# Keys first in the prologue, spread loads of expert weights, and another order within a step

### Which function is being tuned?

```python
k_n = k / (np.linalg.norm(k, axis=-1, keepdims=True) + 1e-06)
for t in range(S):
    y[:, :, t] = np.einsum('bhd,bhde->bhe', q[:, :, t], state)
    v_old = np.einsum('bhde,bhd->bhe', state, kt)
    state = state + bt[:, :, :, None] * np.einsum('bhd,bhe->bhde', kt, vt - v_old)
...
logits = x @ phi                      # (3072, 384) @ (384, 32)
d = softmax over tokens; slot_input = d.T @ x
slot_out[e] = np.maximum(slot_input[e] @ w1[e], 0.0) @ w2[e]
x = softmax over slots @ slot_out
h = x @ w_in; g = np.maximum(0.01 * h, h); out = g @ w_out
```

### Which lines change?

- Prologue: the keys of tiles 0 to 4 are turned first, and the Grams of tiles 0 to 3 are made from keys alone. Tiles 4 to 9 follow with keys and queries together; then the queries of tiles 0 to 3 are turned and their scores made. Queries of tiles 5 to 9 and 0 to 3 are loaded by GpSimd. `beta` is loaded in one DMA for each batch element and group of four tiles, and not all at the start. The warming product after each prologue step is gone; two pairs of narrow ones stand at the start and a pair at each of five places around step 0. ScalarE touches its square-root table at the start.
- Steps: PE's order was old values, old outputs, cross terms, new values, join, state change, outputs, turned outputs. It is now old values, cross terms, old outputs, new values, join, state change, turned outputs, outputs. ScalarE copies `x_turn` ahead of `x_all`.
- Weights: `w1` is loaded in pieces of 512 KB, at most about two in one step, from step 14 on. Homes are rearranged so that more of them come free early, and the first expert of `w2` is loaded in the recurrence too.

```diff
-        for g in range(FIRST, NTILE):
+        for t in range(GROUP + 1):
+            turned_keys(FIRST, t)
+            if t:
+                grams(t - 1)
+        turned_queries(FIRST, GROUP)
+        for t in range(GROUP + 1, LEAD + 1):
+            turned_keys(FIRST, t)
+            turned_queries(FIRST, t)
+            grams_and_scores(FIRST, t - 1)
+        for t in range(GROUP):
+            turned_queries(FIRST, t)
+            if t:
+                scores(t - 1)
+        scores(GROUP - 1)
+        keep_warm()
+        cross_terms(-1, 0)
+        keep_warm()
+        join(-1, 0)
+        keep_warm()
+        for g in range(NTILE):
...
             if g > 0:
                 old_values(g)
+            else:
+                new_values(g)
+            if (t := tile(g + 1)) is not None:
+                cross_terms(g, t)
+            if g > 0:
                 old_outputs(g)
-                cross_and_values(g)
...
-            if g >= 0:
-                state_change(g)
-                outputs(g)
-            if (t := tile(g - 1)) is not None:
-                turned_outputs(t)
...
+            state_change(g)
+            if g > 0:
+                turned_outputs(g - 1)
+            outputs(g)
...
-            if g < -1:
-                keep_warm(1, 2 * P)
```

The loads of `w1` on SyncE's queue (`piece(e, f)` is one third of an expert):

```diff
-            if g >= 18:
+            if g >= 14:
                 sp.wait_ge(y_full, g)
-            if g == 18:
-                load_piece(sp, w1_sb[0], w1, 0, 0, w1_loaded[0])
-            if g == 19:
-                for f in range(1, KD):
-                    load_piece(sp, w1_sb[0], w1, 0, f, w1_loaded[0])
-            if g == 20:
-                sp.wait_ge(inv_t_made, NBATCH)
-            if 20 <= g < 23:
-                for f in range(KD):
-                    load_piece(sp, w1_sb[g - 19], w1, g - 19, f, w1_loaded[0])
+            if g in (14, 16, 18):
+                piece(0, (g - 14) // 2)
+            if g in (17, 19, 21):
+                piece(3, (g - 17) // 2)
+            if g in (20, 22, 23):
+                if g == 20:
+                    sp.wait_ge(inv_t_made, NBATCH)
+                    sp.wait_ge(inv_tok_ready, NBATCH)
+                piece(5, (0, 1, 2)[(20, 22, 23).index(g)])
+            if g >= 16:
+                sp.wait_ge(dS_full, g + 1)
+            if g in (16, 18, 20):
+                piece(1, (g - 16) // 2)
+            if g in (17, 19, 21):
+                piece(2, (g - 17) // 2)
+            if g in (22, 23):
+                piece(6, g - 22)
+        sp.wait_ge(bridge_ready, NTILE)
+        for f in range(KD):
+            piece(7, f)
+        piece(6, KD - 1)
         sp.wait_ge(join_full, NTILE)
         sp.wait_ge(early_ready, NTILE)
-        for e in range(5, 8):
-            load_expert(sp, w1_sb[e], w1, e, w1_loaded[1])
+        load_expert(sp, persistent["w2_sb"][0], w2, 0, persistent["w2_loaded"][0])
```

More of the change, by code:

```diff
@@ L85, in attention_phase @@
     region("slot0")
+    lower, lower_halves = square("lower")
+    inv, inv_halves = square("inv")
+    product = sb("product", [P, 2 * SECOND])
+    small = sb("small", [P, 9, C])
+    scaled = sb("scaled", [P, 2, HALF, HALF])
+    region("slot1", "slot1")
     gram = [sb(f"gram{i}", [P, H, GROUP, C]) for i in range(2)]
-    lower, lower_halves = square("lower")
-    product = sb("product", [P, 2 * SECOND])
-    inv, inv_halves = square("inv")
     inv_tok = sb("inv_tok", [P, NSLOT, HALF])
@@ L120, in mt, with nth_query, nth_scores @@
         return (t + 7) % RING_M
+    def nth_query(t):
+        return t if t > LEAD else (t - GROUP) % (LEAD + 1)
+    def nth_scores(t):
+        return t if t >= LEAD else (t - GROUP) % LEAD
     deep = ctx.enter_context(nc.psum_tensor("deep", [P, 4, 512], F32))
@@ L128, in attention_phase @@
     turned = [ctx.enter_context(nc.psum_tensor(f"turned{i}", [P, 512], F32)) for i in range(2)]
-    constants_loaded, beta_loaded, phi_loaded = sem("constants_loaded"), sem("beta_loaded"), sem("phi_loaded")
+    constants_loaded, phi_loaded = sem("constants_loaded"), sem("phi_loaded")
+    beta_loaded = [sem(f"beta_loaded{m}") for m in range(NBATCH)]
     k_loaded = [sem(f"k_loaded{i}") for i in range(RING_K)]
@@ L181, in gram_banks, with score_banks, in_blocks, load_beta @@
         return slice(2, 4) if t < LEAD and t % 2 else slice(0, 2)
-    def gram_and_scores(t, parts):
-        return deep[parts, gram_banks(t), :].rearrange("p r (h n c) -> p r h n c", h=HP, n=2)
+    def score_banks(t):
+        return slice(2, 4) if t < LEAD and nth_scores(t) % 2 else slice(0, 2)
+    def in_blocks(banks, parts):
+        return deep[parts, banks, :].rearrange("p r (h n c) -> p r h n c", h=HP, n=2)
     def load_q(eng, t, loaded):
+        slot = nth_query(t) % RING_Q
         for b in range(B):
             here = q[b].rearrange("h (s t) d -> s t h d", t=C)[t]
-            eng.dma_start(q_raw[part(b), t % RING_Q, :, 0:D], here).then_inc(loaded[t % RING_Q], 16)
-    by_gpsimd = (2, 4, 5, 6, 7, 8)
+            eng.dma_start(q_raw[part(b), slot, :, 0:D], here).then_inc(loaded[slot], 16)
+    by_gpsimd = range(1, LEAD + 1)
     def q_landed(t):
-        ours = [n for n in range(t + 1) if n % RING_Q == t % RING_Q and (n in by_gpsimd) == (t in by_gpsimd)]
-        return (q_early if t in by_gpsimd else q_loaded)[t % RING_Q], 16 * B * len(ours)
+        own = nth_query(t)
+        ours = [n for n in range(own + 1) if n % RING_Q == own % RING_Q and (n in by_gpsimd) == (own in by_gpsimd)]
+        return (q_early if own in by_gpsimd else q_loaded)[own % RING_Q], 16 * B * len(ours)
+    def load_beta(eng, m):
+        for b in range(B):
+            here = beta[b].rearrange("h (m a t) -> m h a t", a=GROUP, t=C)[m]
+            eng.dma_start(beta_s[part(b), m], here).then_inc(beta_loaded[m], 16)
     block = ctx.enter_context(nc.Block())
@@ L214, in _, with piece @@
         w1_sb, w1_loaded = persistent["w1_sb"], persistent["w1_loaded"]
+        def piece(e, f):
+            load_piece(sp, w1_sb[e], w1, e, f, w1_loaded[e // GROUP])
         for g in range(FIRST - 2, NTILE):
@@ L219, in _ @@
                 load(k_raw, RING_K, k, t, D, k_loaded)
-                if t >= LEAD:
+                if t > LEAD:
                     sp.wait_ge(qT_full, t - RING_Q + 1)
@@ L252, in _ @@
         nc.gpsimd.memset(q_raw[:, :, :, D:], 0.0).then_inc(pads_ready, 1)
[L253 to L259, removed]
+        for t in range(GROUP + 1, GROUP + RING_Q):
+            load_q(pool, t, q_early)
         nc.gpsimd.memset(state[:], 0.0).then_inc(state_ready, 2)
@@ L267, in _ @@
         nc.gpsimd.memset(inv, 0.0).then_inc(inv_clear, 1)
-        for t in range(5, LEAD):
-            pool.wait_ge(qT_full, t - RING_Q + 1)
+        for t in (*range(GROUP + RING_Q, LEAD + 1), *range(GROUP)):
+            pool.wait_ge(qT_full, nth_query(t) - RING_Q + 1)
             load_q(pool, t, q_early)
@@ L407, in turned_outputs, with blocks_of_keys @@
             last.then_inc(turn_full, 1)
[L409 to L414, removed]
-            if g >= 0:
-                pe.wait_ge(state_ready, 2 * g + 4)
+        def blocks_of_keys(banks, ring, t, first, end):
             for h, c in both:
@@ L419, in grams_and_scores, with grams, scores @@
                 rows = slice(par * SECOND, par * SECOND + D)
-                last = nc.tensor.matmul(deep[half(c), gram_banks(t).start + par, p * P:(p + 1) * P], kq_t[rows, kt(t), p, half(c)],
-                                        kq_t[rows, kt(t):qt(t) + 1:qt(t) - kt(t), p, half(c)], start=True, stop=True)
-            last.then_inc(g_full, 1)
+                last = nc.tensor.matmul(deep[half(c), banks.start + par, p * P + first:p * P + end], kq_t[rows, kt(t), p, half(c)],
+                                        kq_t[rows, ring, p, half(c)], start=True, stop=True)
+            return last
+        def grams_and_scores(g, t):
+            pe.wait_ge(kT_ready, t + 1)
+            pe.wait_ge(qT_ready, nth_query(t) + 1)
+            if t >= LEAD:
+                pe.wait_ge(m_ready, t)
+                pe.wait_ge(state_ready, 2 * g + 4)
+            elif t < GROUP + 2:
+                pe.wait_ge(g_ready, t - 1)
+            else:
+                pe.wait_ge(m_ready, nth_scores(t) - 1)
+            blocks_of_keys(gram_banks(t), slice(kt(t), qt(t) + 1, qt(t) - kt(t)), t, 0, P).then_inc(g_full, 1)
+        def grams(t):
+            pe.wait_ge(kT_ready, t + 1)
+            if t >= 2:
+                pe.wait_ge(g_ready, t - 1)
+            blocks_of_keys(gram_banks(t), kt(t), t, 0, SECOND).then_inc(g_full, 1)
+        def scores(t):
+            pe.wait_ge(qT_ready, nth_query(t) + 1)
+            pe.wait_ge(m_ready, nth_scores(t) - 1)
+            blocks_of_keys(score_banks(t), qt(t), t, SECOND, P).then_inc(scores_full, 1)
         def turn(dst, ring, slot, full):
@@ L427, in turn, with turned_keys, turned_queries, keep_warm @@
             last.then_inc(full, 1)
[L429 to L434, removed]
+        def turned_keys(g, t):
```

(136 more changed lines are left out.)

17 lines of the change are left out of this document (9 added, 8 removed).

### What does the profiler show before the change?

How to read it: one execution, slowest core, us unless ns; L and a number is a source line. 1 busy time by engine, 2 the same in 40 slices (tenths; PEclk the granted TensorE clock), 3 DMA queues, 4 the chain that set the end, 5 groups by cost and what they waited for, 6 DMA issues and landing times. The chain is left out here.

```text
span 597.7 us, 19275 instructions
## 1 busy us (share of the span) xinstructions
PE 545.3 (91%) x8125; PEld 484.0 (81%) x8125; DVE 337.9 (57%) x621; ACT 265.8 (44%) x580; POOL 137.7 (23%) x203
## 2 busy tenths in 40 slices
PE   7779999999999999969577785999999999999997
PEld 5568999999999888868423333999999999999997
DVE  1697767676468686312344238556565565655653
ACT  2672666554556422311212043445454554544552
POOL 9925344453253544420000040000000000000000
PEclk9895999997999989966776997999999999999999
DMA  9852343554231112644699840001001010000101
GB/s 140 133 86 38 65 70 61 101 129 75 48 63 21 25 31 58 190 152 159 249 376 373 329 168 1 0 1 53 0 16 36 0 53 0 28 24 0 54 1 53
DMA packets 91352, 51.72 MB, mean 87 GB/s; under 512 B 73872, under 2 KB 87440, under 8 KB 90896
## 3 DMA queue, kind: packets, MB, share of 16 engines
q1 hardware_dynamic: 86192, 48.58, 30.5%
q0 software_dynamic: 1280, 1.28, 1.2%
q10 hardware_dynamic: 3808, 0.79, 1.0%
HBM read 45.91 MB, written 4.72 MB: 85 GB/s over the span
## 5 line engine op out<-in xcount | busy, mean ns | idle before, releaser
L1048 PE MATMUL out_ps<-w_hi,g_hi 128*128 128x384 f32 x384 | 129.4, 337 | 1.6 <-DVE g_lo L1096 1.6
L1049 PE MATMUL out_ps<-w_lo,g_hi 128*128 128x384 f32 x384 | 129.6, 338 | 0.0
L1050 PE MATMUL out_ps<-w_hi,g_lo 128*128 128x384 f32 x384 | 128.8, 335 | 0.0
L1091 DVE TENSOR_TENSOR g_full<-leaked,h_ps 128x512 f32<-128x512 f32 x96 | 65.9, 688 | 93.2 <-ACT leaked L1066 92.9
L1066 ACT ACTIVATE leaked<-h_ps 128x512 f32<-128x512 f32 x96 | 57.4, 599 | 113.8 <-PE h_ps L1038 113.8
L662 DVE TENSOR_TENSOR state<-state,deep 64x768 f32<-64x768 f32 x48 | 45.7, 952 | 55.8 <-PE deep L381 55.0
L1049 PEld LDWEIGHTS out_ps<-w_lo,g_hi 128*128 128x128 f32 x384 | 72.5, 189 | 3.8
L1048 PEld LDWEIGHTS out_ps<-w_hi,g_hi 128*128 128x128 f32 x384 | 72.6, 189 | 2.3 <-issue 2.3
L1050 PEld LDWEIGHTS out_ps<-w_hi,g_lo 128*128 128x128 f32 x384 | 72.5, 189 | 0.0
L1096 DVE TENSOR_TENSOR g_lo<-g_full,g_hi 128x512 fp32r<-128x512 f32 x96 | 65.7, 684 | 0.2
L1071 ACT CAST g_hi<-g_full 128x512 fp32r<-128x512 f32 x96 | 58.9, 613 | 0.6 <-DVE g_full L1091 0.5
(11 more groups left out here) (127 smaller groups left out, 852.3 us busy)
## 6 DMA issues: line engine op xcount, KB each, us to landing
w<-in_moe_w_dram SPq DMA_DIRECT2D x11, 1536.0 KB, 13.9
w<-in_moe_w_dram SPq DMA_DIRECT2D x15, 512.0 KB, 5.2
k_raw<-in_k_dram SPq DMA_DIRECT2D x96, 48.0 KB, 2.6
v_raw<-in_v_dram SPq DMA_DIRECT2D x96, 48.0 KB, 2.3
out_dram<-out_sb SPq DMA_DIRECT2D x24, 192.0 KB, 1.9
w_in_sb<-in_moe_w_in_dram SPq DMA_DIRECT2D x1, 3072.0 KB, 11.1
w_out_sb<-in_moe_w_out_dram SPq DMA_DIRECT2D x4, 768.0 KB, 13.6
q_raw<-in_q_dram SPq DMA_DIRECT2D x60, 48.0 KB, 2.3
```

What stands on the lines that cost most here:

```text
L1048: nc.tensor.matmul(out_ps[i][:, 0:DM], hi, w_hi[k // HALF_KF][:, k % HALF_KF, :], start=(k == 0), stop=False)
L1049: nc.tensor.matmul(out_ps[i][:, 0:DM], hi, w_lo[k // HALF_KF][:, k % HALF_KF, :], start=False, stop=False)
L1050: last = nc.tensor.matmul(out_ps[i][:, 0:DM], lo, w_hi[k // HALF_KF][:, k % HALF_KF, :], start=False, stop=(k == KF - 1))
L1091: nc.vector.tensor_tensor(g_full[k % 2][:], leaked[k % 2][:], h_ps[k % SLOTS][:], ALU.max).then_inc(max_done, 1)
```

### What were the times without the change?

| what | value |
|---|---|
| median of 3 runs | 595.88 us |
| the profiled execution | 599.78 us, span in the profile 597.7 us |
| first copy of `u` (step 0) to last (step 23), starts | 50.7 to 285.9 us |
| last copy of the recurrence on ScalarE (`logits_tok`, L566) starts | 293.83 us |
| first product of the feed-forward phase in the chain that ended last | 367.48 us |
| PE busy | 545.3 us (91%) |
| mean granted TensorE clock | 0.926 |
| expert weights, issue to landing | 13.9 us for 1536 KB, 5.2 us for 512 KB (medians) |

### What happened to the run time?

The edit cost 1.4% of the run time.

The changed kernel took 605.42 us (median of 3 runs, 601.60 to 606.85) against 595.88 us; the ratio is 1.0145, with an interval of 1.0089 to 1.0202. It is slower; whether by more than 2%, these three runs leave open. Timed again beside the kernel before it took 614.36 us (6 executions; 598.71 us before; ratio 1.0259, 1.0168 to 1.0349) and 607.55 us (4 executions; 597.78 us before). Executions of one kernel scatter: the kernel before took 589.42 to 609.79 us in 37 executions on three chips. Two of them show with what: 590.46 us at a mean granted clock of 0.945, 608.67 us at 0.910. Ratios leave the slowest executions out, medians are of all.

A forecast was written before the change was run, and what follows sets the result against it. The prediction saw a different limit on waits in each of three stretches: first solve then ScalarE's copies, the turned outputs' copy, queued weights. Sum: 596 - 6 - 5 - 6 = 579 us, range 570 to 591 us.

The forecast's parts named there:

- Prologue, 6 us gained: Before step 0: Grams from keys alone come about 8 us earlier, until ScalarE's copies limit near 36 us; 6 us won.
- Late steps, 5 us gained: Steps with nothing to make ahead: the new order hides PE's 0.69 us starting wait behind the outputs; eight starts, 5 us.
- Full steps, no gain and no loss: Steps before the late ones: PE has no wait for the copy of the turned outputs there, so nothing is won.
- Spread loads, 6 us gained: Around 256 us: spreading queued weight loads removes most of a 4.19 us standstill and half clock's 4.6 us; 6 counted.
- The way named to the other side: Without warming products PE's clock is at half from 20 us, costing some 12 us, and the stall stays: 597 us.

### Why was the prediction wrong?

It forecast 579 us, from three gains on 596 us; the kernel took 605.42 us (614.36 and 607.55 us when timed again). The main cause is PE's idleness in two waits that the change brings, one of 6.21 us in the prologue and one of 3.35 us in step 16, and the stretches at half clock that follow them. Between the two profiled executions, the stretch up to the new values of step 2 lost 11.05 us and steps 15 to 18 lost 10.33 us; steps 19 to 23 won 16.57 us, and the rest lost 1.09 us. The late wait has the clearer proof. With that late wait filled by products that nobody reads, and nothing else touched, steps 17 and 18 took 17.09 us and not 28.37 us, at a clock of 1.00 and not 0.50, and the kernel took 595.04 us where the changed one took 607.55 us on the same chip (medians of four executions each, which overlap).

- **Prologue, 6 us gained: this step failed, in sign.** That turning keys ahead of queries brings the first solve forward was right in kind (the solved matrix was ready at 36.0 us; before, at 42.7 us), if not in size (the last Gram for it was copied 4 us earlier, not 8). The forecast took ScalarE's copies as the next limit and put no wait among them. It overlooked that the copy of tile 8's Gram overwrites tile 0's and so waits for GpSimd's block made of it, and that GpSimd queues the last query first, which now waits for PE's turning. ScalarE waited 4.26 us, PE 6.21 us, and step 0 began 7.55 us later. With that block made first, step 0 began at 50.28 us and not 58.23 us. Half of this, or all of it, was given back in steps 1 and 2: PE then waited 2.32 us for VectorE's change of the state, half clock followed, and the values of step 3 came at 90.74 us, against 94.71, 95.89 and 90.30 us in three profiles of the changed kernel. So the late start of step 0 is explained; how much of it reaches the total stays open.
- **Late steps, 5 us gained: this step failed, and its cost is the best proved.** The wait of 0.69 us at the start of each late step was hidden as forecast, and a late step at full clock takes 7.89 us and not 8.41 us, 0.52 us less. But the same order moves the outputs, and with them ScalarE's square roots, behind the turned outputs, so that VectorE's norms and then the residual come late in the one step that has norms to do and no keys or Grams to hide them: 3.35 us of waiting, then half clock, 10.33 us for steps 15 to 18 in the profiles. Some 1.5 us of the wait come from VectorE itself, which took 4.95 us from the roots to the residual and not 3.49 us. With the roots ahead of the outputs' copy the wait was 1.25 us, and the kernel took 595.04 us (10 executions) against 597.80 us for the kernel before. The forecast looked at the wait that goes and not at what each engine does next in the new order.
- **Full steps, no gain and no loss: put at nothing, and it was a loss.** The steps that still make Grams ahead cost 0.39 us more each, some 4.7 us over steps 3 to 14; with the old order put back, they took 9.56 us again. The profiles hide it, as the kernel before had one step of 14.44 us at half clock there. Products of two tile shapes now alternate where like shapes stood together; that this is why the order costs time is argued, as no run changed the shapes alone. This agrees with the Trainium skill, "TensorEngine Tiling (Array Packing)", section "Key Properties", by which a change of tiling mode drains TensorE.
- **Spread loads, 6 us gained: the cause stays open.** This was to come from a standstill of 4.19 us after the bunched loads of weights and the half clock behind it. In that stretch the profile won more than forecast: steps 21 to 23 took 22.94 us and not 38.30 us. The standstill of 4.2 us is in no profile with spread loads, and in the only profile of the kernel before, though one profile with spread loads and the old order has a shorter one of 1.31 us at the same products; the bunched loads weren't put back alone. The half clock of the last steps was in that profile too (steps 22 and 23 took 9.96 and 11.74 us), but not in the other one with spread loads and the old order (9.15 and 7.62 us), and steps 22 and 23 had none in any of the eight profiles with the new order (8.64 us at most). So the fuller steps of the new order may hold the clock there as much as the loads do. That is argued from profiles only.
- **The way named to the other side** was a lower clock for want of warming products, 597 us. The half clock came, from 40 to 70 us, where the kernel before had it from about 43 to 60 us. It followed a wait, but the warming products were not put back alone, so their share is not known. Another half clock, which was not foreseen, came after step 16. Nothing was won after step 23 from earlier weights, as said (that stretch took 1.97 us more).

With both waits shortened (the block first, the roots first) the kernel took 589.32 us, the median of six executions from 580.52 to 607.47 us, against 598.71 us for the kernel before and 614.36 us for the changed one on the same chip. So part of the forecast gain was there to be had; how much of the 25 us between the last two belongs to each wait is not known, as on this chip only both edits together ran.

### What carries over to other kernels?

After an order is changed, walk each engine's own list for the step that has the least to hide behind (the first, or the last that still has a batch's work), and ask what now stands in front of the thing PE needs; a copy or a queued DMA ahead of it counts, and so does the buffer that it overwrites. Price a wait of PE of some microseconds not by its length alone but with the half clock that may follow: here, in the profiles, 3.3 us of waiting drew 11 us more. And when one wait is taken away, look for the next: here step 0 came 8 us earlier and met a wait of 2.32 us for VectorE. Where single executions scatter by 3%, lengths of steps in the trace decide what totals can't.

### What was unexpected of the hardware?

- A wait of 3.3 us in steps that are otherwise full was followed by half clock in all five profiles that had it (steps 17 and 18 took 26.13 to 28.37 us, about 15.8 us at full clock). A wait of 1.25 us was followed by 27.73 us for the two steps in one profile and 19.99 us in another, and one profile with no wait over 0.7 us there had 27.25 us. With the old order put back alone, waits of 1.06 and 1.5 us between 225 and 240 us were followed by no half clock. So a short wait doesn't settle whether the clock falls; a filled one kept it up in its one profile. How long half clock lasts varied too: after the same wait of 6.2 us in the prologue it held until about 71, 73 and 58 us in three profiles of the changed kernel, with PE busy nearly all the time once the wait was over.
- VectorE's multiplication of 128x512 elements took 1.34 us beside a GpSimd operation, and 0.68 us in the kernel before, where GpSimd was idle:

```profile
209.22 0.68 DVE L610 TENSOR_TENSOR scaled<-lower,small 128x512 f32<-128x512 f32 x1
```

  For the last batch it was 1.33 or 1.34 us in all six profiles with the new order and the square roots behind the outputs' copy, and 0.68 or 0.69 us in all others. The new order makes the cross terms earlier, and GpSimd, which waits for them, now works while VectorE makes the norms. The Trainium skill, "SBUF — State Buffer", section "SBUF: two separate sides", describes such a case: the two engines share a pair of ports as an exclusive lock. These rows agree with it; no run isolated it.
- Mean clock and time go together from execution to execution of the same kernel: the kernel before took 590.46 us at a mean granted clock of 0.945 and 608.67 us at 0.910, 18.2 us for 0.035 of clock.
